# Turning and pooling the first pair's values in other steps, and pooling the last pair one or two steps later

## The diff under test

Three things. First, the values of pair 0 turn in steps 2, 3 and 3 instead of 1, 2 and 3, ahead of the tile's attention; pieces 1 and 2 go to banks of their own (6 and 5), so that they no longer wait for the query bank, and ScalarE copies both out after the queries of step 3. Second, VectorE pools value piece 1 of pair 0 in halves, one part in step 1 and the rest in step 2, instead of by one reduction and a copy in step 1. Third, for pair 3 VectorE pools its keys one step later (18 to 20 instead of 17 to 19), and GpSimd's ten parts run in steps 19 to 27 (the last two both in 27) instead of 17 to 26.

```diff
         def value_step(i, u):
-            return TPP * i - 1 + u if i else u + 1
+            return TPP * i - 1 + u if i else (2, 3, 3)[u]
...
         def value_bank(i, u):
-            return bank[Q_B]
+            return bank[Q_B if i else (Q_B, B_B, L_B)[u]]
...
-            values = [(i, u) for i in range(PAIRS) for u in range(PIECES) if value_step(i, u) == n]
+            values = [(i, u) for i in range(PAIRS) for u in range(PIECES) if value_step(i, u) == n and (i or u == 0)]
...
             for i in range(1, PAIRS):
-                steps = ((3, 4, 4), (10, 11, 11), tuple(TPP * PAIRS - 19 + g for g in range(GP)))[i - 1]
+                steps = ((3, 4, 4), (10, 11, 11), tuple(TPP * PAIRS - 18 + g for g in range(GP)))[i - 1]
                 at += [(i, 0, g) for g in range(GP) if steps[g] == n]
...
                 steps = ((3, 4, 4, 5, 6, 7, 7, 8), (10, 11, 12, 12, 13, 14, 15, 16, 17, 17),
-                         tuple(TPP * PAIRS - 19 + x for x in range(10)))[i - 1]
+                         tuple(min(TPP * PAIRS - 17 + x, TPP * PAIRS - 9) for x in range(10)))[i - 1]
...
                 for i, u in pieces_with(value_step, n - 1):
-                    keep_values(i, u)
+                    if i or u == 0:
+                        keep_values(i, u)
...
                     keep_keys(0, 2)
+                if n == value_step(0, 1):
+                    keep_values(0, 1)
+                    keep_values(0, 2)
...
-            def pool_values(u):
+            def halve_values(u):
 
                 slot, loads = kv_piece(1, 0, u)
+                buf = kvbuf[:, slot]
                 dve.wait_ge(kv_in[slot], 16 * loads)
-                groups = vp[:, GP * u:GP * (u + 1)]
-                dve.reduce_sum(groups[:, :, 0, :], kvbuf[:, slot].rearrange("p g (r d) -> p g d r", r=POOL),
-                               AX.X).then_inc(v_pooled_dve, 1)
-                dve.wait_ge(v_pooled_dve, 1)
-                dve.reduce_sum(groups[:, :, 1, :], groups[:, :, 0, :].unsqueeze(3), AX.X).then_inc(v_pooled_dve, 1)
+                dve.tensor_tensor(buf[:, :, 0:ROW // 2], buf[:, :, 0:ROW // 2], buf[:, :, ROW // 2:ROW], ALU.add).then_inc(v_halved, 1)
+
+            def pool_rest_of_values(u):
+
+                buf = kvbuf[:, kv_piece(1, 0, u)[0]]
+                dve.wait_ge(v_halved, 1)
+                dve.tensor_tensor(buf[:, :, 0:ROW // 4], buf[:, :, 0:ROW // 4], buf[:, :, ROW // 4:ROW // 2], ALU.add).then_inc(v_halved, 1)
+                dve.wait_ge(v_halved, 2)
+                for copy in range(2):
+                    dve.tensor_tensor(vp[:, GP * u:GP * (u + 1), copy, :], buf[:, :, 0:HD], buf[:, :, HD:2 * HD],
+                                      ALU.add).then_inc(v_pooled_dve, 1)
...
                 if n == 1:
-                    pool_values(1)
+                    halve_values(1)
+                if n == 2:
+                    pool_rest_of_values(1)
...
                 pe.wait_ge(*values_pooled(i, u))
-                pe.wait_ge(qT_kept, n + 1)
+                if i or u == 0:
+                    pe.wait_ge(qT_kept, n + 1)
+                else:
+                    pe.wait_ge(kT_kept, 2)
                 turn_pooled(vp, value_bank(i, u), u).then_inc(vT_ready, 1)
...
+                if n < TPP:
+                    for u in range(PIECES):
+                        if value_step(0, u) == n:
+                            turn_values(0, u, n)
                 U = n - 3
                 if 0 <= U:
                     turn_attention(U, 0)
...
                 for i, u in pieces_with(value_step, n):
-                    turn_values(i, u, n)
+                    if i:
+                        turn_values(i, u, n)
```

More of the change, by code:

```diff
@@ L279, in pooled_attention_soft_moe_squared_relu_kernel @@
         v_pooled_dve = sem("v_pooled_dve")
+        v_halved = sem("v_halved")
         kT_ready = sem("kT_ready")
```

## What the kernel has to compute

```python
# q, k, v: (8 batches, 8 heads, 576, 64)
k_p = k.reshape(B, H, 72, 8, D).mean(axis=3)
v_p = v.reshape(B, H, 72, 8, D).mean(axis=3)
attn = softmax(q @ k_p.T / 8)
x = (attn @ v_p).transpose(0, 2, 1, 3).reshape(4608, 512)

logits = x @ phi                               # (4608, 32)
slot_in = softmax(logits, axis=0).T @ x        # 8 experts x 4 slots
slot_out = relu(slot_in[e] @ w1[e]) @ w2[e]    # for each expert e
x = softmax(logits, axis=1) @ slot_out

out = (s * relu(x @ w_in) ** 2 + b) @ w_out    # 512 -> 2048 -> 512
```

## The kernel as it stood

| what | value |
|---|---|
| time, median of 3 | 639.99 us (638.15 to 641.36) |
| profiled execution: time / span | 642.19 us / 640.4 us |
| TensorE busy over the span | 617.4 us, 96% |
| VectorE, ScalarE, GpSimd busy | 482.9, 444.1, 124.0 us |
| TensorE busy and granted clock from 8 to 18 us | 5.22 of 10 us, 0.92 |
| the same from 18 to 30 us | 10.43 of 12 us, 0.64 |
| the same from 87 to 92 us | 2.91 of 5 us, 0.96 |
| the same from 92 to 105 us | 12.89 of 13 us, 0.89 |

### One profiled run, no edit

The page is one execution under the profiler, slowest core; times in us unless marked ns, Lnnn a source line. Parts: engine busy times, 40 slices in busy tenths (PEclk is TensorE's granted clock), DMA queues, the critical chain, the costliest instruction groups (busy, mean ns, idle before and its releaser), DMA issues.

```text
span 640.4 us, 16526 instructions
## 1 busy us (share of the span) xinstructions
PE 617.4 (96%) x6373; PEld 536.4 (84%) x6373; DVE 482.9 (75%) x803; ACT 444.1 (69%) x746; POOL 124.0 (19%) x126
## 2 busy tenths in 40 slices
PE   7799989999999999999999999999999999999996
PEld 6577667766644358899999999999999999999996
DVE  5888666656647568886778888878888888888876
ACT  2488767776512289986777777777777777777772
POOL 4787886722210020004000000000000000000001
PEclk9699989989999999999999999999999999999999
DMA  9968989693579950001000000000000000000001
GB/s 334 327 199 318 328 253 395 189 364 138 222 301 429 412 216 2 0 1 67 18 17 34 19 33 16 32 17 16 33 16 33 16 33 16 26 23 18 33 18 66
DMA packets 29076, 80.49 MB, mean 126 GB/s; under 512 B 6496, under 2 KB 14688, under 8 KB 27488
## 3 DMA queue, kind: packets, MB, share of 16 engines
q1 hardware_dynamic: 29024, 79.76, 33.7%
HBM read 70.32 MB, written 9.44 MB: 125 GB/s over the span
## 4 chain that ended last, share of the span: by engine, by line
PE 85%; DMA 5%; DVE 3%; POOL 2%; issue 2%; ACT 2%; SPq 0%; DVEq 0%; ACTq 0%; POOLq 0%
PE bank L2154 17%; PE bank L2165 17%; PE bank L2155 17%; PE bank L2059 5%; PE bank L1868 4%; PE bank L1853 2%; DMA kvbuf<-in_k_dram 2%; PE bank L2082 2%; PE bank L1898 2%; PE bank L2089 2%; PE bank L2085 2%; PE bank L1766 2%; PE bank L1995 2%; PE bank L2019 2%; DMA kvbuf<-in_v_dram 2%
## 5 line engine op out<-in xcount | busy, mean ns | idle before, releaser
L1520 DVE TENSOR_TENSOR lo_sb<-a_sb,hi_sb 128x896 fp32r<-128x896 f32 x128 | 140.1, 1094 | 57.1 <-PE bank L2165 55.5
L1122 ACT ACTIVATE hi_sb<-a_sb 128x896 fp32r<-128x896 f32 x128 | 122.2, 955 | 77.1 <-PE bank L2155 74.7
L2155 PE MATMUL bank<-w_lo,hi_sb 128*128 128x256 f32 x381 | 96.9, 283 | 0.0
L2154 PE MATMUL bank<-w_hi,hi_sb 128*128 128x256 f32 x381 | 96.9, 283 | 0.0
L1107 ACT ACTIVATE a_sb<-r_sb 128x512 f32<-128x512 f32 x144 | 91.1, 632 | 6.4
L2165 PE MATMUL bank<-w_hi,lo_sb 128*128 128x256 f32 x381 | 87.1, 283 | 0.0
L1100 ACT ACTIVATE r_sb<-bank 128x512 f32<-128x512 f32 x144 | 83.6, 581 | 0.1
L2154 PEld LDWEIGHTS bank<-w_hi,hi_sb 128*128 128x128 f32 x381 | 73.1, 192 | 0.0
L2155 PEld LDWEIGHTS bank<-w_lo,hi_sb 128*128 128x128 f32 x381 | 73.1, 192 | 0.0
L883 POOL TENSOR_TENSOR pu_sb<-pu_sb,logits 128x256 f32<-128x256 f32 x1 | 0.7, 738 | 334.5 <-DVE x_sb L1578 334.5
L2154 PE MATMUL bank<-t_early,hi_sb 128*128 128x256 f32 x256 | 64.2, 283 | 0.0
(11 more groups left out here) (215 smaller groups left out, 1302.4 us busy)
## 6 DMA issues: line engine op xcount, KB each, us to landing
early_third<-in_moe_w_dram SPq DMA_DIRECT2D x5, 2048.0 KB, 11.6
kvbuf<-in_k_dram SPq DMA_DIRECT2D x12, 768.0 KB, 6.0
kvbuf<-in_v_dram SPq DMA_DIRECT2D x12, 768.0 KB, 5.9
out_dram<-o_sb SPq DMA_DIRECT2D x36, 256.0 KB, 2.2
qbuf<-in_q_dram SPq DMA_DIRECT2D x8, 1024.0 KB, 7.9
early<-in_moe_w_dram SPq DMA_DIRECT2D x4, 2048.0 KB, 11.2
late<-in_moe_w_dram SPq DMA_DIRECT2D x3, 2048.0 KB, 13.4
after_last<-in_moe_w_dram SPq DMA_DIRECT2D x2, 2048.0 KB, 9.0
```

The lines of the kernel that those rows point to most:

```text
L1122: act.activation(hi_sb[:, n % 2, :], a_sb[:, n % ARING, P:2 * CH], ACT.Copy).then_inc(hi_ready, 1)
L1520: dve.tensor_tensor(lo_sb[:, n % 2, :], a_sb[:, n % ARING, P:2 * CH], hi_sb[:, n % 2, :].bitcast(F32), ALU.subtract).then_inc(lo_ready, 1)
L2154: pe.matmul(acc, hi, rhs_hi, start=(k == 0 and (at == AT1 or at % 2 == 1)), stop=False, skip_group_check=True)
L2155: last = pe.matmul(acc, hi, rhs_lo, start=False, stop=False, skip_group_check=True)
```

## Timing with the edit

Run time stayed within half a per cent, up by 0.4%.

| | before | after |
|---|---|---|
| time, median of 12 | 638.99 us (637.20 to 641.36) | 641.33 us (638.71 to 643.80) |
| ratio | | 1.004, 95% interval 1.0022 to 1.0058 |
| profiled execution: time / span | 642.19 / 640.4 us | 641.61 / 639.8 us |
| TensorE busy | 617.4 us, 96% | 617.6 us, 97% |
| TensorE busy and clock, 8 to 18 us | 5.22 of 10 us, 0.92 | 7.06 of 10 us, 0.81 |

The kernel became 2.3 us slower, not 3.5 us faster. Every ratio here compares runs in the chip's faster state alone; it is not the quotient of the two medians beside it and can differ from that by 0.2%. The profiled execution of before happens to be above all its twelve timed ones, so the two spans alone do not show the loss; single traces show the mechanism and the timed runs its price.

A forecast was written before the change was run, and what follows sets the result against it. Behind the attention TensorE runs almost without gaps, so its savings or losses should reach the end. The terms 2.3 + 3.3 - 2.1 gave 3.5 us less, 636.5 us; no range was given, only the rival's about 641 us.

The forecast's parts named there:

- This price: Step 28: pair 3's last value piece, halved and finished by GpSimd in step 27, makes its turn wait some 2.1 us.
- both gains: Steps 2 and 17: 2.3 us from pair 0's earlier scores and 3.3 us from hiding the wait for pair 3's keys.
- 2.3 us of the earlier scores remain.: Step 2: TensorE goes on to the next scores about 2.5 us earlier; 2.3 us remain, partly by less low clock.
- One step more hides the wait for the keys, 3.3 us.: Around step 17: hiding most of VectorE's wait for pair 3's keys saves 2.1 us idle and about 1.2 us clock.
- The rival that the prediction named: Steps 18 and 28: loads land as late, step 18 waits, late turn lowers clock; about 641 us, chances close together.

## Looking back

### Why the prediction was wrong

The prediction was 3.5 us less: 2.3 us from pair 0's values, 3.3 us from a shorter wait for the keys of pair 3, less 2.1 us for a later turn of pair 3's last value piece. Measured were 2.3 us more (ratio 1.004, 1.0022 to 1.0058), and 0.7 us more by the medians of a second timing (1.0015, 0.9993 to 1.0037).

**The main cause of the outcome: pair 3's last value piece is halved and finished in one step, right before its turn.** GpSimd does it in step 27 behind that step's normalisation, 1.15 us and then about 4 us of pooling, and TensorE's turn in step 28 waits for it: 8.34 us from the scores of step 27 to the turn instead of 6.45 us. Two kernels that differ in nothing but the step of that halving, 27 or 26, took 642.24 us (ratio to the kernel before 1.005, 1.0034 to 1.0066) and 638.94 us (0.9994, 0.9974 to 1.0014) on one chip, 3.3 us apart; in the slower one TensorE waits 1.89 us for GpSimd at the turn, in the faster one the turn follows without an idle stretch. And with the whole change but the halving moved from step 27 to step 26 (and the piece before it finished in 25), the kernel took 638.32 us where the whole change took 640.65 us on the same chip, and was faster than the old one (0.9968, 0.9946 to 0.999).

**This price was foreseen and about right.** The prediction had the turn waiting some 2.1 us, from 4 us of GpSimd work that begins at about 130 us; it began at 129.8 us. (It also put the end of the old last piece at 128.2 us, where the row that it names gives 127.0 + 0.59 = 127.6 us; the price does not rest on this.) In the traces it is 1.9 us; in the two timed pairs 3.3 and 2.3 us, each with a standard error of about 0.7 us, an estimate from the spread of their single runs, so 1.9 us is within reach of both. What the timed runs have beyond that was not isolated.

**The failing step: both gains were mis-sized.** They were put at 2.3 + 3.3 = 5.6 us. What the change brings without its late last piece is 640.0 - 638.3 = 1.7 us by the medians (2.0 us by the ratio, with 3.5 us as the far end of its interval), and 0.4 to 1.0 us by the medians with GpSimd one step later. A gain of that size does not cover a price of 2 to 3 us.

- *"2.3 us of the earlier scores remain."* The prediction had TensorE go on to the next scores 2.5 us earlier, once it no longer waits for value piece 0, and keep 2.3 us of that. Pair 0's change alone measured 0.998 (0.9953 to 1.0007), 1.3 us less by the ratio and 0.1 us by the medians, not clear of zero. In the traces, counted from the query turns of step 0, those of step 2 come about 2 us earlier (6.1 us in the mean of the seven traces with this change, 8.0 us of the three without), and those of step 8 1.0 us earlier (31.9 against 32.9 us, single traces from 30.5 to 34.1 us). So it was less from the start, and half of it was lost on the way. Two things that the prediction had at nothing are seen there. VectorE's new adds read two buffers at once and collide with GpSimd's: GpSimd's pair of adds went from 1.14 to 1.86 us. And value piece 1, now pooled in two steps, frees its buffer later: the key load behind it was issued at 23.11 us and not 19.80 us, and landed at 28.44 us and not 27.62 us. What each cost was not isolated. In the first trace of the whole change a third thing came on top: pair 1's first value load took 6.10 us and not 4.54 us, VectorE had it at 37.3 us as before, and TensorE stood idle for 2.66 us and ran at a mean granted clock of 0.57 from 41 to 45 us. That was this one execution: in the other six traces with pair 0's change the load took 4.1 to 4.5 us, and in five of them VectorE had it at 35.3 to 36.9 us.
- *"One step more hides the wait for the keys, 3.3 us."* The 3.3 us were 2.1 us of idle time and 1.2 us of clock. The wait did go: VectorE's 3.57 us are nothing in the trace of after. But with this step alone the kernel measured 1.0009 (0.9983 to 1.0035), no gain. Steps 17 to 21 became 1.7 us shorter (a mean of 18.1 us in eight traces against 19.8 us in the two with the old keys), and steps 21 to 28 became 1.2 us longer (29.8 against 28.6 us), so 0.5 us remained. TensorE's idle stretches of more than 0.25 us between steps 17 and 28 add up to 2.4 us in the mean of either group: the 2.1 us of idle time were not saved but replaced. Most of what replaces them is pauses inside groups of like matmuls, which end 1.2 to 1.6 us after a packet of the instruction queue has landed; the prediction had no term for these.

**The rival that the prediction named** said that the loads land as late as before, so that step 18 waits for what step 17 did, and that the late turn lowers the clock. The first key load of pair 3 did land as late, at 87.68 us against 87.47 us before, but step 18 did not wait for it. And the clock did not fall behind the late turn: it was 1.00 from 134 to 142 us in both traces of the whole change, and 0.79 in that of the kernel before. So the time of about 641 us that it gave was right by luck and not by its mechanism.

**A second rival fell.** Pooling pair 3 later also releases its value loads later (from 100.65 us and not 96.10 us), which could have been the price. With the loads late and the last piece early the kernel was faster than before (638.32 us), so they are not.

The Trainium skill, page "SBUF — State Buffer", section "SBUF: two separate sides", says that VectorE and GpSimd share a port pair, and that a VectorE operation with two SBUF inputs and a GpSimd operation exclude each other for a whole instruction. The traces agree: GpSimd's two adds took 1.86 us beside VectorE's add of two buffers and 1.14 us beside its reduction of one.

### What to carry to other kernels

Before an operation is moved to a later step, add up what its engine does in that step in the order of its program, and compare the end with the consumer's turn: here 1.15 + 4 us did not fit and cost about 2 us, where halving one step earlier cost nothing that could be measured. A gain in an early stage is worth what is left of it later: follow it from step to step, over more than one trace; here 2 us at step 2 were 1 us at step 8. A wait that is taken away counts only if the total idle time falls; here other waits took its place. And an engine's new operation can slow its neighbour's: time each beside the other, as GpSimd's 1.14 and 1.86 us show.

### What was not expected of the hardware

- VectorE's add of 384 elements took 0.51 us in one trace and 1.84 us in another, by where it fell beside GpSimd's adds; its two adds of 192 elements took 1.71 us together.
- TensorE stood idle for 0.3 to 1.6 us, once for 5.22 us, in the middle of groups of like matmuls. Each of the 33 stretches over 0.25 us in ten traces ended 1.2 to 1.6 us after a packet of 16,384 bytes had landed on the instruction queue, and at step 28 such idle time vanished where TensorE waited for GpSimd just before. The Trainium skill, page "Runtime: NRT & Kernel Launch", section "Instruction fetch mechanics", says that an engine's sequencer fetches its next block of instructions by a DMA queue of its own while it works, mostly hidden. The traces bear out such a queue, and show that here the fetch was not always hidden.
